# Transposing 18 attention tiles on TensorE instead of VectorE in a fused mLSTM and two-layer kernel

**Profiler page.** The page is one execution under the profiler, slowest core; times in us unless marked ns, Lnnn a source line. Parts: engine busy times, 40 slices in busy tenths (PEclk is TensorE's granted clock), DMA queues, the critical chain, the costliest instruction groups (busy, mean ns, idle before and its releaser), DMA issues.

```text
span 836.0 us, 15132 instructions
## 1 busy us (share of the span) xinstructions
PE 827.6 (99%) x5514; PEld 816.4 (98%) x5514; DVE 536.7 (64%) x1111; ACT 491.5 (59%) x1088; POOL 264.8 (32%) x291
## 2 busy tenths in 40 slices
PE   8999999999999999999999999999999999999998
PEld 7899999999999999999999999999999999999998
DVE  5898798898897988888856644444444444444432
ACT  5698676767766757768658753444444444444443
POOL 2654221322222223111102353433333333434332
PEclk7699999999999999999999999999999999999999
DMA  8685444453644444436033200000000000000000
GB/s 264 234 236 146 122 115 109 123 142 90 173 111 109 120 108 108 130 101 165 13 104 88 86 1 1 25 1 25 1 24 2 24 1 24 2 24 1 1 25 25
DMA packets 28260, 66.96 MB, mean 80 GB/s; under 512 B 9401, under 2 KB 15385, under 8 KB 25625
## 3 DMA queue, kind: packets, MB, share of 16 engines
q1 hardware_dynamic: 27608, 64.54, 27.1%
q10 hardware_dynamic: 576, 1.44, 0.5%
HBM read 60.87 MB, written 4.03 MB: 78 GB/s over the span
## 4 chain that ended last, share of the span: by engine, by line
PE 95%; DMA 1%; DVE 1%; ACT 1%; POOL 0%; issue 0%; SPq 0%; DVEq 0%
PE hps L957 43%; PE acc L971 41%; PE att L882 5%; PE att L846 2%; PE att L873 2%; PE att L862 2%; DMA wts<-m_rows 1%; PE att L887 1%; DVE gate L625 0%; ACT wts L476 0%; PE att L888 0%; DMA m_rows<-x 0%; DMA x<-in_gates_ends 0%; DVE x L681 0%; POOL wout L391 0%
## 5 line engine op out<-in xcount | busy, mean ns | idle before, releaser
L957 PE MATMUL hps<-xth,win 128*128 128x384 f32 x1280 | 350.2, 338 | 0.0
L971 PE MATMUL acc<-wout,ghi 128*128 128x320 f32 x1536 | 346.8, 312 | 0.0
L957 PE MATMUL hps<-xtl,win 128*128 128x384 f32 x768 | 259.4, 338 | 0.0
L971 PEld LDWEIGHTS acc<-wout,ghi 128*128 128x128 f32 x1536 | 258.2, 188 | 0.0
L971 PE MATMUL acc<-wout,glo 128*128 128x320 f32 x768 | 237.3, 309 | 0.0
L957 PEld LDWEIGHTS hps<-xth,win 128*128 128x128 f32 x1280 | 229.2, 188 | 0.4 <-DVE xtl L689 0.2
L438 POOL TENSOR_TENSOR glo<-hact,ghi 128x384 fp32r<-128x384 f32 x128 | 130.2, 1017 | 217.0 <-ACT ghi L600 217.0
L957 PEld LDWEIGHTS hps<-xtl,win 128*128 128x128 f32 x768 | 144.5, 188 | 0.0
L971 PEld LDWEIGHTS acc<-wout,glo 128*128 128x128 f32 x768 | 144.0, 188 | 0.0
L595 ACT ACTIVATE hact<-hact 128x384 f32<-128x384 f32 x128 | 67.3, 526 | 130.3 <-DVE hact L818 130.3
L818 DVE TENSOR_SCALAR hact<-hps 128x384 f32<-128x384 f32 x128 | 71.2, 556 | 104.5 <-PE hps L957 104.4
(11 more groups left out here) (139 smaller groups left out, 687.9 us busy)
## 6 DMA issues: line engine op xcount, KB each, us to landing
raw<-in_qk SPq DMA_DIRECT2D x20, 960.0 KB, 7.2
wts<-m_rows SPq DMA_DIRECT2D x24, 512.0 KB, 8.5
kvo<-in_kvo SPq DMA_DIRECT2D x21, 484.0 KB, 7.8
x<-in_w_all SPq DMA_DIRECT2D x12, 352.0 KB, 6.6
wts<-in_w_all SPq DMA_DIRECT2D x12, 352.0 KB, 3.0
q_of_three<-in_q_trios SPq DMA_DIRECT2D x20, 180.0 KB, 2.6
out_x<-hsum SPq DMA_DIRECT2D x16, 160.0 KB, 1.9
x<-in_w_all ACTq DMA_DIRECT2D x4, 352.0 KB, 6.6
```

Of the source, the lines that this page charges most:

```text
L957: last = nc.tensor.matmul(hps[t % 2][:, 0:NT], win[:, j, w, :], x[:, kk, :], start=(i == 0), stop=(i == len(parts) - 1))
L971: last = nc.tensor.matmul(acc[u][:, 0:DM], g[t % GR][:, cols], wout[:, j, w, :], start=(j == 0 and i == 0), stop=(j == NF - 1 and i == 2))
```

**Starting point.**

| | before |
|---|---|
| median of three runs | 837.92 us (837.72 to 838.56) |
| the profiled execution | 837.72 us, span 836.0 us |
| mean granted TensorE clock | 0.983 |
| TensorE busy | 827.6 us (99%) |
| VectorE busy | 536.7 us (64%) |
| ScalarE busy | 491.5 us (59%) |
| GpSimd busy | 264.8 us (32%) |
| chain that ended last, TensorE's share | 95% |

**Reference program.**

```python
def _attn_ref(q, k, v, i_gate, f_gate, o_gate):
    B, H, S, D = q.shape                       # 4, 8, 768, 40
    ...
    for t in range(S):
        m_new = np.maximum(f_gate[:, :, t] + m, i_gate[:, :, t])
        f_stab = np.exp(f_gate[:, :, t] + m - m_new)
        i_stab = np.exp(i_gate[:, :, t] - m_new)
        m = m_new
        C = f_stab[..., None, None] * C + i_stab[..., None, None] * np.einsum('bhd,bhe->bhde', vt, kt)
        n = f_stab[..., None] * n + i_stab[..., None] * kt
        h_tilde = np.einsum('bhde,bhe->bhd', C, qt)
        nq = np.einsum('bhd,bhd->bh', n, qt)[:, :, None]
        y[:, :, t] = sigmoid(o_gate[:, :, t]) * h_tilde / np.maximum(np.abs(nq), 1.0)

def reference(...):
    x = attn_out.transpose(0, 2, 1, 3).reshape(3072, 320)
    h = x @ moe_w_in;  x = (np.maximum(h, 0) ** 2) @ moe_w_out       # 320 -> 2048 -> 320
    h = x @ moe2_w_in; return np.where(h > 0, h, np.exp(np.minimum(h, 0)) - 1) @ moe2_w_out
```

**Change tried.**

`x1` of tiles 6 to 23 is transposed by TensorE into the PSUM bank `A2`, by the same function as the first six, and `xth` and `xtl` are made from that bank. The three transposes of a tile stand behind the first product of step `start_of(g) + 5`. The vector transposes and `x1_turned` are gone; the wait of `state_added` on `xt_ready` follows every tile, since `A2` is now shared throughout. `x2_rest` and `m0` get memory of their own instead of parts of `gate` and `hact`.

```diff
-def turned_at(t):
-
-    g = tile_at(t, 4)
-    return g if g is not None and g >= 2 * T else None
...
-        x1_turned = sb("x1_turned", [P, 3 * P])
-        x2_rest = [gate[i][:].rearrange("t h d -> t (h d)")[:, 0:2 * REM].rearrange("t (a n) -> t a n", a=2) for i in range(2)]
+        x2_rest = [sb(f"x2_rest_{i}", [P, 2, REM]) for i in range(2)]
...
-        m0 = hact[:, 2, 0:2]
+        m0 = sb("m0", [P, 2])
...
                         if g is not None:
-                            x_hi(g, (g // T) % 2, g % T, A2 if g < 2 * T else x1_turned)
+                            x_hi(g, (g // T) % 2, g % T, A2)
...
-                if g - 2 < 2 * T:
-                    wait(dve, "xt_ps", g - 1)
+                wait(dve, "xt_ps", g - 1)
...
-            def turned(src, dst, a, quadrants):
-
-                rows = src[a * 32:(a + 1) * 32, :].rearrange("t (b f) -> t b f", f=32)
-                blocks = dst.rearrange("f (k t) -> f k t", t=P)[:, :, a * 32:(a + 1) * 32]
-                for q in quadrants:
-                    n = len(range(q, src.shape[1] // 32, 4))
-                    last = nc.vector.transpose(blocks[q * 32:(q + 1) * 32, 0:n], rows[:, q::4])
-                return last
...
                         if g is not None:
-                            x_lo(g, (g // T) % 2, g % T, A2 if g < 2 * T else x1_turned)
-                        g = turned_at(t)
-                        if g is not None:
-                            dve.wait_ge(s["x_ready"], g + 1)
-                            for a in range(4):
-                                last = turned(x1[g % 2][:], x1_turned[:], a, range(4))
-                            last.then_inc(s["xt_ps"], 1)
+                            x_lo(g, (g // T) % 2, g % T, A2)
...
                 else:
-                    pe.wait_ge(s["xt_ready"], min(g, 2 * T))
-                    pe.wait_ge(s["state_ready"], g)
+                    pe.wait_ge(s["xt_ready"], g)
...
                     if t in FIRST_STATES:
                         state_added(FIRST_STATES[t])
+                    g = transposed_at(t)
+                    if g is not None and g >= 2 * T:
+                        x1_transposed(g)
                     g = tile_at(t, 0)
                     if g is not None:
                         scores(g)
```

More of the change, by code:

```diff
@@ L384, in copy_rest @@
                 wait(pool, "xt_ps", TILES + i - 1)
-                nc.gpsimd.tensor_copy(x2_rest[i % 2], x2[:, i, 2 * P:DM].unsqueeze(1).broadcast_to([P, 2, REM]))\
+                nc.gpsimd.tensor_copy(x2_rest[i % 2][:], x2[:, i, 2 * P:DM].unsqueeze(1).broadcast_to([P, 2, REM]))\
                     .then_inc(s["rest_ready"], 1)
@@ L905, in x2_transposed @@
                     pe.wait_ge(s["den_ready"], TILES)
-                transposed(x2[:, i, :], x2_rest[i % 2].rearrange("p a n -> p (a n)"), (A0, A1, A2)[w])
+                transposed(x2[:, i, :], x2_rest[i % 2][:].rearrange("p a n -> p (a n)"), (A0, A1, A2)[w])
             def keep_warm(products):
```

**Estimate beforehand.** The prediction took TensorE to bound the kernel from end to end. It added 5.7 us for 18 trios of transposes to 837.9 us, making 843.6 us, and forecast 843.5 us, range 842.3 to 845.5 us.

**After the run.** New time over old: 1.0069, so slower.

The changed kernel takes 843.82 us (842.83 to 845.56) against 838.53 us (837.72 to 839.29) for the kernel before, five runs each: a ratio of 1.0069, 95% interval 1.0053 to 1.0086, so slower by 4.4 to 7.2 us. The medians differ by 5.3 us, a quotient of 1.0063; the ratio is worked out from more runs than the five (eight of the changed kernel).

The account below looks back on a forecast made before the run.

Parts of the forecast that it names:

- The bound: Whole kernel: TensorE sets the time, busy 99% of the span, so only work taken from or added to it counts.
- the largest wait that VectorE causes TensorE: Kernel before the change: TensorE waits for VectorE 0.2 us in all at most, so relieving VectorE frees nothing needed.
- The price: TensorE's stream, tiles 6 to 23: each added trio of transposes costs 0.31 to 0.33 us, 5.6 to 5.9 us for 18.
- The sum: Whole kernel: 837.9 us before plus 5.7 us for the added transposes gives 843.6 us.
- No wait in the new place: Behind an attention tile's first product: x is complete some 2.9 us before TensorE transposes it, so TensorE does not wait.
- The other side: At each of 18 tiles: hidden TensorE waits on VectorE, 0.35 us or more, vanish; kernel ends at 837.5 us; faster: chance 0.02.

**Why the prediction was right.**

**The bound.** It said that TensorE bounds the kernel from end to end, so that only what is taken from or added to TensorE counts. That held. Before and after the change TensorE is busy for all of the 300 us from 120 to 420 us, at the full granted clock. A kernel with neither kind of transpose (VectorE's 288 taken out, TensorE's 54 not put in) took 838.18 us against 838.49 us for the kernel before: taking about 70 us of busy time from VectorE moved nothing. With TensorE's transposes in and the vector ones kept as dead work, the kernel took 843.82 us (843.14 to 845.39), the changed kernel's time, 843.82 us, within the spread of the runs. The 30.5 us for which ScalarE had waited for VectorE's transposes were slack of the same kind: after the change ScalarE waits 34.3 us more for TensorE's first products.

One reading on the way was too narrow. The prediction called 0.2 us the largest wait that VectorE causes TensorE. That holds for the loads of the first product only; the trace of the kernel before also has one wait of 1.4 us and one of 1.0 us. All of them lie before the first product, that is in the first 35.2 us, which the change does not touch, so the conclusion stands.

**The price.** It priced a trio of transposes at 0.31 to 0.33 us, read from the same trio in the second layer: 0.33 us in the chain, of which about 0.02 us is given back by the next first product (1.39 us instead of 1.41 or 1.42). In the first layer, among the attention's work, the trio cost 0.311 us for each of 18 tiles, 5.60 us in all, counted as 18 equal jumps between the two traces. **This is the main cause of the measured outcome: 54 instructions of 0.11 us each in the stream of an engine that has no idle time from tile 6's scores on.** With the trios left out the loss was gone (ratio 0.9996), and with each of them issued twice the kernel took 850.40 us, with jumps of 0.65 to 0.67 us. The sum came out closer than its parts: it added 5.7 us to a first median of 837.9 us, while the five runs of the kernel before gave 838.53 us and the medians differ by 5.3 us. Both offsets are within the spread of the runs, and they cancel.

A single one of these transposes is recorded with a duration of 272 ns, and three of them by that number would be 0.82 us, 14.7 us for all; that is not what they cost. Durations of matmuls overlap; the distance between starts is the price, and the chain of work shows it. The Trainium skill, "TensorE: Matmul & The Clock Gate", section "Part 4: PE-mode transpose", gives about 275 ns for a transpose of 128 by 128 in the context of a kernel (the figure for one in isolation beside it is for bf16; the tiles here are fp32). The record's duration here, 272 ns, agrees with it; the cost in the stream, 0.11 us, is well under half of it. The same section says that the upper level of the clock does not engage for transposes. Here the granted clock stayed at 1.00 (2.4 GHz) through all 18 trios, so nothing of that kind was to be seen; but each is only 0.33 us between dense products, and no run here shows a longer stretch of transposes alone at that level.

**No wait in the new place.** It expected x to be ready some 2.9 us before TensorE comes to transpose it. The timeline of VectorE in the changed kernel, with the chain, for the same attention tile:

```profile
317.91 0.20 DVE L676 COPY x<-x 128x64 f32<-128x64 f32 x1
...
321.19 0.22 PE att L863 x2
321.41 0.11 PE att L864
```

x is complete at 318.11 us and its transposes hold the chain from 321.19 us: 3.1 us of slack. TensorE's list of waits after the change has no wait for x beyond those in the first 40 us, and the chain runs through the trios without a gap. The stricter wait of the state's matmuls on the previous tile's copies cost nothing either: that list has none for it, and the kernel without transposes, which kept that wait, lost nothing.

**The other side.** It named, as the strongest way to a faster kernel, short waits of TensorE on the loaded VectorE that the busy shares hide, worth 0.35 us or more at each tile. There are none: the kernel with neither kind of transpose follows the kernel before step for step over all 18 tiles.

**What it did not have.** There is one jump of 0.52 us at the scores of tile 6, which is before the first moved trio. It is in the trace of the changed kernel, in that of the kernel with the vector transposes kept as dead work, and, with 0.38 us, in that with each trio issued twice. The two kernels without TensorE's transposes, the one before and the one with neither kind, do not have it. In the changed kernel's chain it is a gap for which no releaser is seen, and scores that take 1.08 us in place of 0.84 us (before: 0.84 us, no gap):

```profile
93.38 0.37 issue
93.76 1.08 PE att L823 x8
```

TensorE's instructions up to there are the same in all five kernels. Gaps of this kind before earlier scores are in the kernel before as well, 0.97 us at 57.56 us and 0.19 us at 76.24 us, and with the dead vector transposes they measured 0.17 us (there GpSimd's write of q is seen as the releaser) and 0.36 us: single gaps move by up to 0.8 us from one trace to another. Whether the one at tile 6 comes from the change, and by what, stays open; it was not tried. It happens once and is a tenth of the outcome. The start, up to the first product, takes 34.4 to 36.9 us in the five traces, one trace for each kernel, and does not follow the transposes: the shortest is with each trio issued twice, the longest with neither kind. So a single profile carries an offset there, here 1.36 us of the 7.5 us by which the two spans differ.

**What to carry to other kernels.**

On an engine that is busy without a gap, an added instruction costs its distance in the stream, and relief of an engine that it does not wait for is worth nothing: VectorE's busy time fell by 69 us, and 5.6 us of TensorE's were paid. Take the price from the chain around the same instruction elsewhere in the same kernel, not from its recorded duration (0.11 us against 0.27 us here). Before an operation is moved to "its" engine, ask which engine has slack; here slow 32 by 32 transposes on an engine that is 64% busy beat fast ones on the engine that sets the end.

**What the runs showed of the hardware.**

Three fp32 transposes of 128 by 128 between dense products take 0.33 us of TensorE's stream, and six in a row take 0.66 us, so 0.11 us each. That is as much as one of the 16 matmuls with 41 columns in the attention's sums: 1.71 us for 16 in the chain, 0.107 us each. So at 41 and at 128 columns the price was the same. The chain of the changed kernel has a third group beside them, the state's matmuls (L838), which also put out 41 columns but load weights of 40 columns in place of 128:

```profile
119.05 0.74 PE att L838 x16
...
123.39 1.71 PE att L858 x16
```

They cost 0.74 / 16 = 0.046 us each, less than half of the 0.107 us. In these rows the price follows the columns of the weights that are loaded, not those that are put out. The loads run beside the matmuls of the instructions before; no experiment changed a transpose's load alone, so that this is what sets its 0.11 us is argued, not shown.
